# Two expert layers: from blocks of 768 tokens to blocks of 512, with seven products in both projections

**Profiler page.** One profiled execution on the slowest core, in us unless ns is written; L12 is line 12 of the kernel. 1 busy time (PEld: TensorE's weight loads), 2 busy tenths in 40 slices (PEclk: granted clock), 3 DMA queues, 4 the chain that ended last, 5 costly groups with the idle time before them and its releaser, 6 DMA issues.

```text
span 880.1 us, 14881 instructions
## 1 busy us (share of the span) xinstructions
PE 854.5 (97%) x5660; PEld 778.2 (88%) x5660; DVE 620.6 (71%) x976; ACT 448.3 (51%) x928; POOL 66.6 (8%) x84
## 2 busy tenths in 40 slices
PE   5998799999999999999999999999999999999998
PEld 5887699999989999999999898998899889898997
DVE  7998887787776666765567887787755658655464
ACT  8999976545655344553445553434423235232332
POOL 5665510000000000000000000000000000000000
PEclk9999989999999999999999999999999999999999
DMA  8889925645525434344352554635544435535321
GB/s 193 194 189 202 190 89 190 205 156 192 214 88 218 174 119 180 132 168 155 111 212 72 200 174 153 236 136 198 209 179 151 172 108 191 203 135 188 108 84 72
DMA packets 44192, 143.94 MB, mean 164 GB/s; under 512 B 5120, under 2 KB 15200, under 8 KB 44128
## 3 DMA queue, kind: packets, MB, share of 16 engines
q1 hardware_dynamic: 44128, 143.07, 50.2%
HBM read 108.97 MB, written 34.08 MB: 163 GB/s over the span
## 4 chain that ended last, share of the span: by engine, by line
PE 84%; SPq 7%; issue 3%; DVE 2%; ACT 2%; DMA 2%; ACTq 0%
PE ps_h L603 37%; PE ps_y L639 22%; PE ps_y L632 21%; PE ps_h L552 2%; SPq L293 2%; DMA qbd<-in_qt 2%; SPq L304 1%; SPq L305 1%; SPq L300 1%; SPq L289 1%; DVE hsum L1110 1%; SPq L301 1%; DVE xs_lo L981 1%; PE ps_s L475 0%; SPq L306 0%
## 5 line engine op out<-in xcount | busy, mean ns | idle before, releaser
L1110 DVE TENSOR_TENSOR hsum<-hsum,ps_h 128x384 f32<-128x384 f32 x322 | 176.8, 551 | 166.7 <-PE ps_h L603 164.0
L603 PE MATMUL ps_h<-xs_hi,wc_hi 128*128 128x384 f32 x644 | 218.9, 340 | 1.7 <-DVE hsum L1110 1.5
L603 PE MATMUL ps_h<-xs_lo,wc_hi 128*128 128x384 f32 x644 | 217.3, 337 | 0.0
L603 PE MATMUL ps_h<-xs_hi,wc_lo 128*128 128x384 f32 x644 | 217.1, 337 | 0.0
L825 ACT ACTIVATE act_out<-act_out,sb 128x768 f32<-128x768 f32 x48 | 49.5, 1032 | 228.2 <-DVE act_out L1125 228.2
L603 PEld LDWEIGHTS ps_h<-xs_hi,wc_hi 128*128 128x128 f32 x644 | 121.2, 188 | 12.3 <-issue 1.5
L603 PEld LDWEIGHTS ps_h<-xs_lo,wc_hi 128*128 128x128 f32 x644 | 121.1, 188 | 8.9
L1131 DVE TENSOR_TENSOR g_lo<-act_out,g_hi 128x768 fp32r<-128x768 f32 x96 | 91.6, 954 | 49.6 <-ACT g_hi L836 49.5
L603 PEld LDWEIGHTS ps_h<-xs_hi,wc_lo 128*128 128x128 f32 x644 | 121.1, 188 | 0.0
L639 PE MATMUL ps_y<-wo_hi,g_hi 128*128 128x512 f32 x288 | 112.7, 391 | 1.5 <-ACT xsum L846 1.5
L639 PE MATMUL ps_y<-wo_hi,g_lo 128*128 128x512 f32 x288 | 114.0, 396 | 0.0
(11 more groups left out here) (91 smaller groups left out, 1097.4 us busy)
## 6 DMA issues: line engine op xcount, KB each, us to landing
wc_hi<-wc_kept SPq DMA_DIRECT2D x30, 896.0 KB, 4.5
wc_lo<-wc_kept SPq DMA_DIRECT2D x30, 896.0 KB, 6.5
wstage<-in_w_out SPq DMA_DIRECT2D x48, 512.0 KB, 3.5
wc_kept<-wc_hi SPq DMA_DIRECT2D x16, 896.0 KB, 3.6
wc_kept<-wc_lo SPq DMA_DIRECT2D x16, 896.0 KB, 6.3
wstage<-in_w_in SPq DMA_DIRECT2D x18, 512.0 KB, 7.1
kall<-in_kt SPq DMA_DIRECT2D x16, 288.0 KB, 4.7
qbd<-in_qt SPq DMA_DIRECT2D x32, 144.0 KB, 4.4
```

Source lines behind the costliest of these rows:

```text
L603: mm = pe.matmul(o, wc[a][:, sl % 2, W_SLOT[k], c * P:(c + 1) * P], xs[x][:, X_SLOT[k], c, :], start=(c == 0 and q == 0), stop=(c == 1 and ...
L1110: dve.tensor_tensor(part(sl, *out_at), part(sl, *in_at), ps_h[:, prod_number(sl, pos) % 2, 0:TH], op).then_inc(h_added, 1)
```

**Old kernel.**

| what | value |
|---|---|
| time, median of 3 runs | 879.97 us |
| span of the profiled execution | 880.1 us |
| PE busy | 854.5 us (97%) |
| DVE busy | 620.6 us (71%) |
| ACT busy | 448.3 us (51%) |
| POOL (GpSimd) busy | 66.6 us (8%) |
| chain that ended last | PE 84%, of it 80% in lines 603, 639 and 632 |
| HBM traffic | 143 MB, 163 GB/s over the span |

**Reference program.**

```python
h = x @ w_in                                   # 2304x512 @ 512x2048
g = np.where(h > 0.0, h, np.exp(np.minimum(h, 0.0)) - 1.0)
x = g @ w_out                                  # 2304x2048 @ 2048x512

h = x @ w_in2
r = np.maximum(h, 0.0)
out = (s * (r * r) + b) @ w_out2
```

**Modification.**

- Blocks are 512 tokens, four to a layer; the first 256 tokens of each layer are a block of their own ("plain" slots) with ordinary products in both projections. There are 80 slots in place of 48: 16 plain and 64 fast.
- In a fast slot both projections use seven products. Every matmul has 256 moving columns. Four of the up products are accumulated in PSUM on one another, so `hsum` is formed by four copies (ACT) and three adds (DVE). The down projection needs sums of `g` (four DVE operations, `sum_g`), each of its seven operands is split, and one product (`gather`) goes by DVE to SBUF each slot. Six products stay in PSUM over the eight slots, and seven DVE adds (`final`) combine them after a block.
- The sums of weights are made in the plain slots and stored unsplit. Every slot loads raw weights and sums of both projections and splits them again: ACT makes the high parts, GpSimd the low parts.
- The low parts of `x` are made by DVE and GpSimd together, 4 and 3 of 7; for the first fast block all 7 by GpSimd.

```diff
-    TB = 768
+    TB = 512
     TH = TB // 2
-    ORDER = (1, 6, 7, 5, 3, 4, 2)
+    ORDER = (1, 2, 6, 7, 5, 4, 3)
...
+            def lo_w(kind, sl, part):
+                _, z0, z1 = w_parts(sl)[part]
+                first = 0 if is_plain(sl) else 1
+                to = (wc, wo)[kind]
+                pool.wait_ge(w_hi[kind], w_number(sl, part) + 1)
+                pool.tensor_tensor(to[1][:, sl % 2, z0:z1, :], unit_stage(kind, sl)[:, first + z0:first + z1, :],
+                                   to[0][:, sl % 2, z0:z1, :].bitcast(F32), ALU.subtract).then_inc(w_lo[kind], 1)
...
+            def w_parts(sl):
+                return ((0, 0, 4),) if is_plain(sl) else ((0, 0, 3), (1, 3, 7))
...
+            for sl in range(SLOTS):
...
+                if sl + 1 < SLOTS:
+                    lo_w(0, sl + 1, 0)
+                if sl + 1 < SLOTS and not is_plain(sl + 1):
+                    lo_w(0, sl + 1, 1)
+                lo_w(1, sl, 0)
+                if not is_plain(sl):
+                    lo_w(1, sl, 1)
...
-            def down(sl, unit):
+            def down(sl, pos):
+                k = down_order(sl)[pos]
...
+                for c in range(2):
+                    for q, (a, x) in enumerate(((0, 0), (0, 1), (1, 0))):
+                        if layer == 0:
+                            weight = wo[a][:, sl % 2, W_SLOT[k], c * P:(c + 1) * P]
+                            moving = g[x][:, sl % 2, G_SLOT[k], :]
+                        else:
+                            weight = g[x][:, sl % 2, G_SLOT[k], c * P:(c + 1) * P]
+                            moving = wo[a][:, sl % 2, W_SLOT[k], :]
...
+            def lo_g(sl, part):
...
+                dve.tensor_tensor(g[1][:, sl % 2, z0:z1, :].rearrange("p k x -> p (k x)"), x,
+                                  g[0][:, sl % 2, z0:z1, :].rearrange("p k x -> p (k x)").bitcast(F32),
+                                  ALU.subtract).then_inc(g_ready, 1)
```

More of the change, by code:

```diff
@@ L256, in x_quarter, with is_plain, count, a_number @@
-        def x_quarter(blk, r, c):
-            at = (blk % NB) * TB + r * TH
+            return sl % FP
+        def is_plain(sl):
+            return block_of(sl) == 0
+        def count(sl, plain, fast):
+            plains = FP * layer_of(sl) + min(sl % PER, FP)
+            return plain * plains + fast * (sl - plains)
+        def prod_number(sl, pos):
+            return count(sl, 2, PROD) + pos
+        def a_number(sl, k):
+            return count(sl, 1, 4) + (0 if is_plain(sl) else A_SIDE[k])
@@ new lines, in g_number, with sum_number, w_number, w_unit @@
+        def g_number(sl, part):
+            return count(sl, 2, 4) + part
+        def sum_number(sl):
+            return count(sl, 0, 4)
+        def w_parts(sl):
+            return ((0, 0, 4),) if is_plain(sl) else ((0, 0, 3), (1, 3, 7))
+        def w_number(sl, part):
+            return count(sl, 1, 2) + part
+        def w_unit(kind, sl):
+            if kind == 0:
+                return max(2 * sl - 1, 0)
+            return min(2 * sl + 2, 2 * SLOTS - 1)
+        W_UNITS = sorted(((w_unit(kind, sl), kind, sl) for kind in range(2) for sl in range(SLOTS)))
@@ L275, in y_evac, with x_by_dve, x_dve_number @@
[L275 to L284, removed]
+            return x_quarter(bi, *{1: (0, 0), 2: (0, 1), 4: (1, 1)}[k])
+        def x_by_dve(bi, k):
+            return bi % NB != 0 and k in X_BY_DVE
+        def x_dve_number(bi, k):
+            firsts = (bi + NB - 1) // NB
+            return 4 * (bi - firsts) + X_BY_DVE.index(k)
@@ L380, in _ @@
[L380 to L385, removed]
[L386 to L391 removed]
+                if left in (4, 3, 2):
+                    load_unit(4 - left)
@@ new lines, in _ @@
+            store_sums(0)
+            for u in range(3, 2 * SLOTS):
+                if is_plain(W_UNITS[u - 2][2]):
+                    store_sums(u - 2)
+                load_unit(u)
+                _, kind, sl = W_UNITS[u]
+                if kind == 1 and layer_of(sl - 1) == 1:
+                    if block_of(sl - 1) == 1 and pair_of(sl - 1) == 0:
+                        store_plain()
+                    if block_of(sl - 1) > 1 and pair_of(sl - 1) == 1:
+                        store(NB + block_of(sl - 1) - 2)
@@ new lines, in _ @@
+            for sl in range(1, SLOTS):
+                after_fast = not is_plain(sl - 1)
+                behind = sl >= 2 and not is_plain(sl - 2)
+                if is_plain(sl):
+                    plain(sl, 0)
+                    if behind:
+                        down(sl - 2, 5)
+                        down(sl - 2, 6)
+                    if after_fast:
+                        for pos in range(3):
+                            down(sl - 1, pos)
+                    else:
+                        plain_down(sl - 1, 0)
+                    plain(sl, 1)
+                    if after_fast:
+                        for pos in range(3, 5):
+                            down(sl - 1, pos)
+                    else:
+                        plain_down(sl - 1, 1)
+                else:
+                    product(sl, 1)
+                    product(sl, 2)
+                    if behind:
+                        down(sl - 2, 5)
+                        down(sl - 2, 6)
+                    if not after_fast:
+                        plain_down(sl - 1, 0)
+                    product(sl, 6)
+                    if after_fast:
+                        down(sl - 1, 0)
+                        down(sl - 1, 1)
+                    else:
+                        plain_down(sl - 1, 1)
+                    product(sl, 7)
+                    product(sl, 5)
+                    if after_fast:
+                        down(sl - 1, 2)
+                    product(sl, 4)
+                    if after_fast:
+                        down(sl - 1, 3)
+                    product(sl, 3)
+                    if after_fast:
+                        down(sl - 1, 4)
@@ L665, in _ @@
+            for pos in range(5, 7):
+                down(SLOTS - 2, pos)
+            for pos in range(7):
+                down(SLOTS - 1, pos)
         @block.scalar
@@ new lines, in hi_x @@
+            def hi_x(bi, k):
+                at, start = X_SLOT[k], x_start(bi)
+                if k in SUMMED:
+                    act.wait_ge(x_sum, len(SUMMED) * bi + SUMMED.index(k) + 1)
+                elif bi < NB:
+                    act.wait_ge(x_ready, PAIRS + 1)
+                else:
+                    act.wait_ge(y_final, NF * (bi - NB + 1))
+                if bi % NB > 0:
+                    act.wait_ge(prod_ready, prod_number(start - 1, at) + 1)
+                elif bi > 0:
+                    act.wait_ge(prod_ready, prod_number(start - FP, 0))
+                act.activation(xs[0][:, at, :, :], x_source(bi, k), ACT.Copy).then_inc(x_hi, 1)
@@ new lines, in hi_w @@
+            def hi_w(kind, sl, part):
+                u = w_unit(kind, sl)
+                _, z0, z1 = w_parts(sl)[part]
+                first = 0 if is_plain(sl) else 1
+                if part == 0:
+                    act.wait_ge(st_loaded[u % 3], W_LANDED[u])
+                    if kind == 0 and sl == 0:
+                        act.wait_ge(scores_ready, PAIRS)
+                        act.wait_ge(dscores_ready, PAIRS)
+                    elif kind == 0 and sl >= 2:
+                        act.wait_ge(prod_ready, prod_number(sl - 1, 0))
+                    elif kind == 1 and sl < 2:
+                        act.wait_ge(values_ready, PAIRS + 1)
+                    elif kind == 1:
+                        act.wait_ge(down_done, down_number(sl - 1, 0))
+                act.activation((wc, wo)[kind][0][:, sl % 2, z0:z1, :], st[u % 3][:, first + z0:first + z1, :],
+                               ACT.Copy).then_inc(w_hi[kind], 1)
@@ new lines, in evacuate_plain @@
+            def evacuate_plain(layer):
+                act.wait_ge(down_done, down_number(PER * layer + FP, 0))
+                act.wait_ge(xp_split, layer + 1)
+                for m in range(2):
+                    act.activation(xy[:, 2 * m:2 * m + 2, 0:TH],
+                                   ps_y[:, Y_BANK[(2, 7)[m]], :].rearrange("p (c x) -> p c x", x=QC),
+                                   ACT.Copy).then_inc(act_evac, 1)
+            for sl in range(SLOTS):
+                layer, p = layer_of(sl), pair_of(sl)
+                bi = NB * layer + block_of(sl) - 1
+                middle = elu_exp if layer == 0 else affine
+                more = sl + 1 < SLOTS
+                after_fast = sl > 0 and not is_plain(sl - 1)
+                if after_fast:
+                    hi_g(sl - 1, 0)
+                    hi_g(sl - 1, 1)
+                elif sl > 0:
+                    hi_g(sl - 1, 1)
+                if is_plain(sl):
+                    if sl > 0:
+                        hi_w(0, sl + 1, 0)
+                        if not is_plain(sl + 1):
+                            hi_w(0, sl + 1, 1)
+                    if after_fast:
```

(152 more changed lines are left out.)

876 lines of the change are left out of this document (367 added, 509 removed).

**Predicted.** It took GpSimd and DVE, one after the other, to bound the slots: 105 of attention + 64 x 12.3 + 16 x 8.5 + 12 for the tail = 1040 us. Predicted: 1030 us, range 910 to 1120.

**After the run.** Slower: a run takes 52.7% more time than it did.

The kernel after takes 1347.61 us (median of 4 runs, 1336.85 to 1358.32) against 880.06 us. The ratio is 1.527, with a 95% interval of 1.5207 to 1.5332; ratios use only executions in the fast state, here all but the one of 1358.32 us. The direction was forecast; the size was not, since the range ended at 1120 us. The profiled execution is of 1336.85 us, its span 1334.4 us.

A forecast was written before the change was run, and what follows sets the result against it.

The forecast's parts named there:

- The direction: Whole kernel: the change makes it slower, chance 0.86, against 0.12 for faster and 0.02 for the same.
- The gain on TensorE: Matmuls: 5% fewer columns at 0.45 ns each, 9.8 us per fast slot, about 839 us if PE set the pace.
- The engine named first, ACT: Fast slots: ACT's copies, ELU and rounding take 10.1 to 10.7 us in layer 0, above PE, about 9.5 in layer 1.
- The exclusion: Slots: GpSimd can't subtract beside DVE reading two SBUF operands; one after the other they take 11 to 13 us.
- the rest: Outside the slots: 105 us of attention and 12 us for the tail.
- the price of a fast slot: Each of 64 fast slots takes 12.3 us, with GpSimd and DVE one after the other.
- GpSimd's rate: GpSimd's 3584 subtracted columns per slot take 6.5 to 7 us, from 576 columns in 1.15 us.
- A plain slot: Each of 16 plain slots takes 8.5 us, with 5.6 us of matmuls.
- The strongest way to the other side: Slots: GpSimd and DVE interleave better, ACT and PE set about 10 us per slot, 860 us; faster had chance 0.12.

**Why the direction was right and the size wrong.**

The main cause of the measured 1.527: GpSimd subtracts the low parts of the weights in every slot, and while it does, a DVE instruction with two operands in SBUF can't run. With those subtractions cut the kernel took 976.7 us, 371 less than the 1347.6 of the change. DVE's instructions after the attention lost 366 us above the shortest of their form with them, and 26 us without. Of the 468 us that the change costs, those subtractions are about four fifths. It isn't that GpSimd is too slow for them: cut into pieces of 256 columns they made GpSimd busy 283 us longer and the kernel 133 us faster.

**The gain on TensorE was right.** The prediction had 5% fewer columns, a rate of 0.45 ns per column and 839 us if TensorE set the pace. Matmuls of 256 columns start every 0.118 us (0.46 ns per column), and with GpSimd's work cut the steady fast slot is 9.93 us, for 9.8 predicted.

**The engine named first, ACT, wasn't the limit.** It was put at 10.1 to 10.7 us per fast slot of layer 0, above TensorE. In slots of 9.93 us ACT was busy 90%, about 9.0 us. The prediction had added up the durations of ACT's instructions, and in the trace one that follows another starts before it ends (404.49 us behind a start at 404.23 with 0.36 us, in the kernel after).

**The exclusion was read rightly from one overlap.** A GpSimd instruction of 0.72 us that took 2.34 beside a DVE subtraction was the one overlap that the prediction had. In the kernel after, DVE forms with a PSUM operand were never stretched: 102 of 192 additions to `hsum` overlapped GpSimd and took 0.42 us all the same. A sum of g, 256 columns with both operands in SBUF, went from 0.43 us free to 2.2 us on average where it overlapped (54 of 64).

**The terms that were mis-sized: the slots.** The prediction was 105 + 64 x 12.3 + 16 x 8.5 + 12 = 1040 us. The trace has 15.88 us per fast slot and 12.4 per plain one, with 120 us for the rest (117 predicted). That is 229 us more in the fast slots and 62 in the plain ones, 291 of the 294 us that the span of 1334 has over the sum. So the step that failed is the price of a fast slot, 12.3 us for both engines one after the other, and with it that of a plain slot. The range ended at 1120 us, so it left no room for such an error. Three things are in it:

- GpSimd's rate. The prediction took it from one row, 1.15 us for 576 columns of a strided layout, and set 6.5 to 7 us per slot. The weights' instructions took 1.83 us for 768 columns and 2.38 for 1024 when nothing collided: 2.15 ns for each further column, and 8.4 us per slot. A row that the prediction used for the overlap had pointed there: 256 columns in 0.72 us, alone. This term is 1.4 to 1.9 us of the 3.58 us per fast slot that were missing. The table in the Trainium skill (GPSIMD Engine Reference, Elementwise — side-by-side cycle accounting) has 4497 ns for an addition of 2048 fp32 elements. From that an estimate is 2.2 ns per column, which the traces bear out.
- A collision is priced by what stands behind it, and not by the sum of both engines' times. The prediction added them up. With the right rate that gives 8.4 + 6.2 = 14.6 us, near the steady 15.0, but other runs show that the sum doesn't set the slot. With GpSimd's work on the down weights cut it fell to 10.4 us per slot and the steady slot stayed at 15.0 us, 1254.8 us in all, because the remaining pair of instructions ran into the sums of g, behind which DVE empties the PSUM bank that TensorE waits for (3.6 us a time). One wait that made this pair start later brought the slot to 11.3 us and the time to 1095.1. With GpSimd's instructions in pieces of 256 columns the sum rose to 16.3 us and the steady slot fell to 13.2. With all of GpSimd's work in long instructions the same wait gave only 1310.5 us (14.35 us per slot), and together with an earlier emptying of the bank it made the kernel slower, 1430.2 us; a rule that gives all these slot times was not found.
- The plain slots and the block changes. A plain slot was taken as 8.5 us. Even without GpSimd's subtractions it is 9.95 us, of which the store of the weight sums explains 1.1 (8.8 us without it). The distance of two gathers over a block change is 23.3 us, against 15.0, which the prediction didn't count; it is 15.1 against 9.93 without GpSimd's work. Block changes lift the mean fast slot from 15.0 to 15.88 us. The plain slots without the store are still 3.2 us above their matmuls; TensorE waits 1.5 us of it for DVE's low part of g, and the rest stays open.

**The strongest way to the other side** was that the two engines interleave better than one overlap shows, with 860 us. In part they do: with instructions of 256 columns a slot took 13.2 us where the sum is 16.3. But the time was still 1214.7 us. Even with GpSimd's subtractions left out, and almost no collisions, the change would lose: 976.7 us, and 957.2 with the stores cut as well. The slot of 10 us that this way assumed was then met (9.93); it had left out the plain slots and the block changes.

**Less sharing gained more than another order.** With all low parts of the weights back on DVE, 324 us more work for the engine that was busiest, the time fell from 1347.6 to 1159.1 us and DVE's busy time fell too. It was the fastest form of the changed kernel that leaves nothing out, and it is still 32% slower than the kernel before: DVE is then busy 94% in the middle of a block and sets a slot of 12.0 us. In this form the change asks more element-wise work than TensorE's saving of 5% pays for. Which part of it is to blame no run separates: 324 us of DVE's 995 are the low parts of the weights, which the kernel before made once in a layer for the up projection, and a form with seven products in the down projection that keeps them split was not timed.

**What to carry to other kernels.**

Don't count GpSimd as a free engine beside a DVE that reads two SBUF operands: take the sum of their times as a first estimate, and then ask which DVE instruction the collision will stretch and who waits behind it. Take an engine's rate from a row of the same layout, and let the range cover the other rows. If the work must stay on GpSimd, cut its instructions to the size of DVE's (1347.6 to 1214.7 us here) and look at which DVE work they meet: kept away from the stretch of DVE that frees a PSUM bank, half of the work cost 160 us less, but all of it only 37 us less.

**What the runs showed of the hardware that was not expected.**

- The price of a collision depends on its granularity: pieces of 256 columns made GpSimd busy 283 us longer and the kernel 133 us faster.
- GpSimd took 1.15 us for 576 columns in one layout (pairs of every four elements, in the attention) and 1.26 us for 512 contiguous ones: the strided reads were the faster per column. Why, no run here shows.
- TensorE's granted clock averaged 0.876 of full speed in the profiled execution of the changed kernel and 1.00 in the 80 us in the middle of a block without GpSimd's subtractions. One case: TensorE had stood idle for 3.27 us, and the matmuls behind the first started 0.213 us apart in place of 0.118. From 376.0 to 379.4 us the granted clock was 0.56, so most of that stretch had the lower level, 1.2 GHz.

```profile
375.65 0.58 PE L664 MATMUL ps_h<-xs_hi,wc_hi 128*128 128x256 f32 x1 [3.27 <-DVE yacc L1179]
376.03 0.41 PE L664 MATMUL ps_h<-xs_lo,wc_hi 128*128 128x256 f32 x1
376.25 0.41 PE L664 MATMUL ps_h<-xs_hi,wc_lo 128*128 128x256 f32 x1
...
376.00:379.40 3.40, 3.40 (x19) 3.40 (x19) 0.89 (x2) 1.22 (x2) 3.04 (x2) 0.56 0.59 233
```

- After 115 us 1174 matmuls of the changed kernel started 0.19 to 0.26 us behind the one before in stretches at the lower level, 112 us more than at 0.118 each. With GpSimd's subtractions cut it was 161 matmuls and 15 us. So up to 97 of the 371 us that the subtractions cost are TensorE's slower matmuls. How much of that is hidden behind other engines, no run separates.
